# New SBUF layouts for the turned probabilities, a new order of the softmax sums' row, and a reordered start of an attention and two-MLP kernel

**Trace summary.** The page is one execution under the profiler, slowest core; times in us unless marked ns, Lnnn a source line. Parts: engine busy times, 40 slices in busy tenths (PEclk is TensorE's granted clock), DMA queues, the critical chain, the costliest instruction groups (busy, mean ns, idle before and its releaser), DMA issues.

```text
span 2580.1 us, 34545 instructions
## 1 busy us (share of the span) xinstructions
PE 2528.9 (98%) x11352; PEld 2113.9 (82%) x11352; DVE 2136.3 (83%) x2286; ACT 1721.3 (67%) x1983; POOL 164.9 (6%) x131
## 2 busy tenths in 40 slices
PE   6999999999999999999999999999999999999999
PEld 5778888887888888888888788888888888888887
DVE  6778888887888888878888788888888888878876
ACT  3757667766676667766676666767676667666666
POOL 5000000000000000000000000000000000000000
PEclk8999999999999999999999999999999999999999
DMA  6212422243222211232223422232112212232220
GB/s 201 46 46 53 82 45 45 45 59 75 45 45 46 65 37 37 44 66 37 37 37 45 65 37 37 37 59 51 37 37 52 58 37 37 45 65 37 33 37 9
DMA packets 208582, 129.23 MB, mean 50 GB/s; under 512 B 40352, under 2 KB 184992, under 8 KB 208544
## 3 DMA queue, kind: packets, MB, share of 16 engines
q1 hardware_dynamic: 207248, 125.20, 27.2%
q10 hardware_dynamic: 1296, 3.54, 0.3%
HBM read 42.07 MB, written 12.68 MB: 21 GB/s over the span
## 4 chain that ended last, share of the span: by engine, by line
PE 83%; SPq 6%; DMA 4%; DVE 3%; ACT 2%; issue 2%; ACTq 0%; DVEq 0%
PE sums L308 14%; PE sums L310 14%; PE sums L309 14%; PE h_bank L308 11%; PE h_bank L310 11%; PE h_bank L309 11%; SPq L230 6%; DMA pt_lo<-turned 3%; PE s_bank L308 3%; PE s_bank L310 2%; PE s_bank L309 2%; DVE pt_lo L814 1%; ACT relu L633 1%; ACT act_full L638 1%; ACT pt_hi L603 1%
## 5 line engine op out<-in xcount | busy, mean ns | idle before, releaser
L838 DVE TENSOR_TENSOR act_lo<-act_full,act_hi 128x1024 fp32r<-128x1024 f32 x768 | 1015.2, 1322 | 30.9 <-ACT act_hi L615 4.5
L845 DVE CAST act_hi<-act_full 128x1024 fp32r<-128x1024 f32 x764 | 541.0, 708 | 196.1 <-ACT act_full L638 126.3
L627 ACT ACTIVATE act_full<-h_bank 128x1024 f32<-128x1024 f32 x384 | 394.3, 1027 | 376.0 <-PE h_bank L310 321.9
L308 PE MATMUL h_bank<-in_hi,w_hi 128*128 128x512 f32 x1536 | 600.9, 391 | 10.3 <-DVE in_lo L834 9.3
L308 PE MATMUL sums<-act_hi,w_hi 128*128 128x512 f32 x1536 | 598.2, 389 | 2.4 <-ACT w_raw L649 1.3
L310 PE MATMUL sums<-act_lo,w_hi 128*128 128x512 f32 x1536 | 599.3, 390 | 0.0
L310 PE MATMUL h_bank<-in_lo,w_hi 128*128 128x512 f32 x1536 | 598.6, 390 | 0.0
L309 PE MATMUL h_bank<-in_hi,w_lo 128*128 128x512 f32 x1536 | 598.5, 390 | 0.0
L309 PE MATMUL sums<-act_hi,w_lo 128*128 128x512 f32 x1536 | 597.6, 389 | 0.0
L633 ACT ACTIVATE relu<-h_bank 128x1024 f32<-128x1024 f32 x384 | 392.5, 1022 | 121.4 <-PE h_bank L310 118.9
L638 ACT ACTIVATE act_full<-relu 128x1024 f32<-128x1024 f32 x384 | 407.3, 1061 | 10.6
(11 more groups left out here) (118 smaller groups left out, 1848.7 us busy)
## 6 DMA issues: line engine op xcount, KB each, us to landing
pt_lo<-turned SPq DMA_DIRECT2D x752, 96.0 KB
inv_b<-inv_row SPq DMA_DIRECT2D x48, 256.0 KB, 4.5
y_t<-w_raw SPq DMA_DIRECT2D x48, 256.0 KB, 4.3
q_raw<-q_t SPq DMA_DIRECT2D x46, 256.0 KB, 4.2
kv_late<-kv_t SPq DMA_DIRECT2D x12, 512.0 KB, 4.9
relu<-w_all SPq DMA_DIRECT2D x8, 256.0 KB, 5.3
probs<-kv_t SPq DMA_DIRECT2D x2, 512.0 KB, 10.5
turned<-kv_t ACTq DMA_DIRECT2D x2, 512.0 KB, 14.1
```

The lines of the kernel that those rows point to most:

```text
L308: nc.tensor.matmul(out, w_parts[0], m_parts[0], start=start, stop=False)
L627: nc.scalar.activation(act_full[:, p % 2, :], h_bank[p % 2][:, :], ACT.Gelu_apprx_sigmoid)\
L838: nc.vector.tensor_tensor(act_lo[p % 4][:, :], act_full[:, p % 2, :], act_hi[p % 4][:, :].bitcast(F32), ALU.subtract).then_inc(act_split, 1)
L845: nc.vector.tensor_copy(act_hi[p % 4][:, :], act_full[:, p % 2, :]).then_inc(act_hi_done, 1)
```

**Timings so far.**

| | us |
|---|---|
| median of 3 plain runs | 2566.37 (2564.61 to 2567.3) |
| profiled execution, whole | 2581.91 |
| its span | 2580.1 |
| TensorE matmuls busy | 2528.9 (98%) |
| VectorE busy | 2136.3 (83%) |
| ScalarE busy | 1721.3 (67%) |
| GpSimd busy | 164.9 (6%) |

**Reference program.**

```python
kv_pool = kv.reshape(B, H // 4, 4, W // 4, 4, C).mean(axis=(2, 4))
k = v = kv_pool.reshape(B, -1, C) @ w_sr          # 768 keys of 128
s = (q @ k.transpose(0, 2, 1)) / sqrt(C)
a = exp(s - s.max(-1)); a /= a.sum(-1) + 1e-9
x = (a @ v).reshape(24576, 128)
h = x @ moe_w_in;  x = (h * sigmoid(1.702 * h)) @ moe_w_out     # 2048 wide
h = x @ moe2_w_in; y = relu(h) ** 2 @ moe2_w_out                # 2048 wide
```

**Modification.** The turned probabilities get a layout in which what goes from one source group to one destination group is one contiguous row of 768 numbers in each partition; the readers of `pt_hi` and `pt_lo` see four groups of 128 tokens, 768 numbers apart. The reciprocals' row is ordered by partition first and subtile second. Queries 0 and 1 are loaded on SP behind keys and values, query 1 into `inv_b`; the fetch of tile 0's row waits until its low part is made. SP issues the load of query 3 behind the last weights. TensorE does tile 0's third transposes before tile 1's first scores and the fourth before the second. On VectorE `invert(0)` changes places with `early_max(1, 0)` and `next_max(2, 3)` moves up one pair; GpSimd makes query 2's low part one weight later; ScalarE makes query 0's high part two units later.

```diff
-        turned = sb("turned", [128, KB, SUB, 32])
-        pt_hi = sb("pt_hi", [128, KC, TOK], F32R)
-        pt_lo = sb("pt_lo", [128, KC, TOK], F32R)
+        turned = sb("turned", [128, GROUPS, KC, SUB, 32])
+        pt_hi = sb("pt_hi", [128, GROUPS, KC, SUB * 32], F32R)
+        pt_lo = sb("pt_lo", [128, GROUPS, KC, SUB * 32], F32R)
...
+        q_second = inv_b[:, :]
...
         def move(eng, i):
-            src = turned[32 * i:32 * i + 32, :, :, :].rearrange("p (c g) s u -> p c g (s u)", g=GROUPS)
             for g in range(GROUPS):
-                dst = pt_lo[32 * g:32 * g + 32, :, 128 * i:128 * i + 128].bitcast(F32)
-                eng.dma_start(dst, src[:, :, g, :]).then_inc(turned_in, 16)
+                dst = pt_lo[32 * g:32 * g + 32, i, :, :].bitcast(F32).rearrange("k c t -> k (c t)")
+                src = turned[32 * i:32 * i + 32, g, :, :, :].rearrange("k c s u -> k (c s u)")
+                eng.dma_start(dst, src).then_inc(turned_in, 16)
...
             def load_q(a):
-                sp.wait_ge(q_lo_done, 2 if isinstance(a, int) and a == 3 else a)
+                if not (isinstance(a, int) and a == 0):
+                    sp.wait_ge(q_lo_done, a)
...
-                sp.dma_start(inv_row[0, :].rearrange("(s p) -> p s", p=128), inv_sum[:, :],
-                             allow_slow_non_contiguous=True).then_inc(inv_out, 16)
+                sp.dma_start(inv_row[0, :].rearrange("(p s) -> p s", p=128), inv_sum[:, :]).then_inc(inv_out, 16)
 
             def fetch_inv(a):
+                if isinstance(a, int) and a == 0:
+                    sp.wait_ge(q_lo_done, 2)
...
-            load_q(1)
+            load_q(0)
+            sp.dma_start(q_second, q_t[:, TOK:2 * TOK]).then_inc(q_second_in, 16)
...
-            load_q(3)
             spread_inv(0)
             fetch_inv(0)
             for n in range(12, W_CHUNKS):
                 sp.wait_ge(w_lo_done, n - 7)
                 load_w(n)
+            load_q(3)
...
                 last = three_passes(yx_bank, (v_hi[batch][:, at], v_lo[batch][:, at]),
-                                    (pt_hi[:, c, :], pt_lo[:, c, :]), c == 0, c == KC - 1)
+                                    (pt_hi[:, :, c, :], pt_lo[:, :, c, :]), c == 0, c == KC - 1)
...
             early_turn(1)
+            early_turn(2)
             early_score(1, 0)
-            early_turn(2)
+            early_turn(3)
             early_score(1, 1)
-            early_turn(3)
...
-                if n == 5:
-                    act.dma_start(q_raw[:, :], q_t[:, 0:TOK]).then_inc(q_in, 16)
             act.dma_start(eye_sb, eye).then_inc(eye_in, 16)
             for u in range(KV_UNITS):
-                if u == 2:
+                if u == 4:
                     split_q_hi(0)
                 kv_hi(0, u)
-            split_q_hi(1)
+            split_second_q_hi()
...
-                nc.vector.transpose(turned[:, :, j, :],
-                                    probs[:, j, :].rearrange("p (b u) -> p b u", u=32)).then_inc(turned_done, 1)
+                nc.vector.transpose(turned[:, :, :, j, :],
+                                    probs[:, j, :].rearrange("p (c g u) -> p g c u", c=KC, g=GROUPS)).then_inc(turned_done, 1)
...
-                                        inv_b[:, :].rearrange("c (s i u) -> c i s u", s=SUB, u=32),
+                                        inv_b[:, :].rearrange("c (i u s) -> c i s u", s=SUB, u=32),
...
+            invert(0)
             early_max(1, 0)
-            invert(0)
...
             for p in range(PAIRS):
+                if p == 1:
+                    next_max(2, 3)
                 if p == 2:
-                    next_max(2, 3)
                     turn(2, 2)
                     turn(2, 3)
...
                 if n == 1:
                     split_q_lo(1)
-                if n == 5:
+                if n == 6:
                     split_q_lo(2)
```

More of the change, by code:

```diff
@@ L22 @@
 KC = KEYS // 128
-KB = KEYS // 32
 HALF_KEYS = KEYS // 2
@@ L129, in attention_mlp_mlp @@
         all_probs = probs[:, :, :].rearrange("p s k -> p (s k)")
-        all_turned = turned[:, :, :, :].rearrange("p b s u -> p (b s u)")
+        all_turned = turned[:, :, :, :, :].rearrange("p g c s u -> p (g c s u)")
         kv_slot = [relu[:, 0, :], relu[:, 1, :], w_raw[:, :], kv_late[:, :], act_full[:, 0, :], act_full[:, 1, :]]
@@ L144, in attention_mlp_mlp @@
         w_in = [sem(f"w_in{n}") for n in range(W_CHUNKS)]
+        q_second_in = sem("q_second_in")
         q_third_in = sem("q_third_in")
@@ L222, in of_subtile @@
         def of_subtile(part, j):
-            return part[:, :, :].rearrange("k c (i s u) -> k c i s u", s=SUB, u=32)[:, :, :, j, :]
+            return part[:, :, :, 32 * j:32 * j + 32].rearrange("k i c u -> k c i u")
         def move(eng, i):
-            src = turned[32 * i:32 * i + 32, :, :, :].rearrange("p (c g) s u -> p c g (s u)", g=GROUPS)
             for g in range(GROUPS):
-                dst = pt_lo[32 * g:32 * g + 32, :, 128 * i:128 * i + 128].bitcast(F32)
-                eng.dma_start(dst, src[:, :, g, :]).then_inc(turned_in, 16)
+                dst = pt_lo[32 * g:32 * g + 32, i, :, :].bitcast(F32).rearrange("k c t -> k (c t)")
+                src = turned[32 * i:32 * i + 32, g, :, :, :].rearrange("k c s u -> k (c s u)")
+                eng.dma_start(dst, src).then_inc(turned_in, 16)
         @block.sync
@@ L564, in _, with split_second_q_hi @@
         def _(act):
+            def split_second_q_hi():
+                act.wait_ge(q_second_in, 16)
+                nc.scalar.activation(q_parts(1)[0][:, :], q_second, ACT.Copy).then_inc(q_hi_done, 1)
             def split_third_q_hi():
@@ L570, in split_q_hi @@
             def split_q_hi(a):
-                if isinstance(a, int) and a < 2:
-                    act.wait_ge(q_in, 16 * (a + 1))
+                if isinstance(a, int) and a == 0:
+                    act.wait_ge(q_in, 16)
                 else:
-                    act.wait_ge(q_in, 16 * a)
+                    act.wait_ge(q_in, 16 * (a - 1))
                     act.wait_ge(scores_done, SUB * a)
@@ L602, in split_pt_hi @@
                     act.wait_ge(turned_in, MOVES * a)
-                nc.scalar.activation(pt_hi[:, c:c + 2, :], pt_lo[:, c:c + 2, :].bitcast(F32), ACT.Copy)\
+                nc.scalar.activation(pt_hi[:, :, c:c + 2, :], pt_lo[:, :, c:c + 2, :].bitcast(F32), ACT.Copy)\
                     .then_inc(pt_hi_done, 1)
@@ L808, in turn @@
                     positive(dve, turned_in, MOVES * (a - 1))
-                nc.vector.transpose(turned[:, :, j, :],
-                                    probs[:, j, :].rearrange("p (b u) -> p b u", u=32)).then_inc(turned_done, 1)
+                nc.vector.transpose(turned[:, :, :, j, :],
+                                    probs[:, j, :].rearrange("p (c g u) -> p g c u", c=KC, g=GROUPS)).then_inc(turned_done, 1)
             def split_pt_lo(a, c):
                 dve.wait_ge(pt_hi_done, KC // 2 * (a - 1) + c // 2 + 1)
-                nc.vector.tensor_tensor(pt_lo[:, c:c + 2, :], pt_lo[:, c:c + 2, :].bitcast(F32),
-                                        pt_hi[:, c:c + 2, :].bitcast(F32), ALU.subtract).then_inc(pt_lo_done, 1)
+                nc.vector.tensor_tensor(pt_lo[:, :, c:c + 2, :], pt_lo[:, :, c:c + 2, :].bitcast(F32),
+                                        pt_hi[:, :, c:c + 2, :].bitcast(F32), ALU.subtract).then_inc(pt_lo_done, 1)
             def split_early_lo(j):
@@ L988, in split_q_lo @@
                 pool.wait_ge(q_hi_done, a + 1)
-                raw = q_third if isinstance(a, int) and a == 2 else q_raw[:, :]
+                raw = {1: q_second, 2: q_third}.get(a, q_raw[:, :]) if isinstance(a, int) else q_raw[:, :]
                 nc.gpsimd.tensor_tensor(lo[:, :], raw, hi[:, :].bitcast(F32),
```

**After the run.** Run time went down by 0.70%.

| | before | after |
|---|---|---|
| median of plain runs, us | 2565.99 (4 runs) | 2547.94 (2547.21 to 2548.81, 4 runs) |
| profiled execution, us | 2581.91 | 2547.61 |

The ratio of the plain runs is 0.9930, with a 95% interval of 0.9913 to 0.9947: the change takes 18 us off, well beyond the 0.2% that can be told from nothing. The forecast was 2547.7. The profiled execution is now 0.3 us from the plain median, where it was 15.9 above it before. Rival B, which put the plain median at 2532, is out. Every median in this document leaves out the four executions on record that ran in a slow state (2850 to 9104 us).

A forecast was written before the change was run, and what follows sets the result against it. TensorE was taken as the bound, at 52.02 us a tile, with time lost in late tiles and the start. Gains of 0.75 + 0.8 + 5.7 + 1.9 + 19.0 + 6.05 = 34.2 from 2581.9 gave 2547.7 us; range 2530 to 2558.

The forecast's parts named there:

- Rival B: Plain runs lose as much to late moves as the profiled one, the 15.5 being overhead elsewhere: 2532 us, chance 0.18.
- case A: Whole kernel: all terms hold as summed, 2547.7 us, or 2542 to 2553 with bounds; chance 0.47.
- C: Reciprocals' row: 16 B runs land no sooner, being still a tiny write; 2553.4 us, chance 0.14.
- E: Value matmuls pay for each of four starts; at 10 ns a run 34.6 us, so 2582; chance 0.06.
- F: VectorE becomes the limit through the slower scaling; up to its bound no more than 2548.3 us; chance 0.05.
- D: Moves are not quicker, or are hidden anyway in plain runs; 9.2 us are left, so 2557; chance 0.10.
- Part 6: Moves of turned probabilities: quicker issue and landing end late tiles, -19.0 us in the loop, -3.0 and -3.05 in the third tile.
- part 3: Reciprocals' row in the start, 128 runs of 16 B: lands in 4.5 us, -5.7 us; no gain in later tiles.
- part 4: Start, tile 0's transposes ahead of tile 1's scores: values hidden by about 2 us behind the broadcast, gaining nothing.
- Parts 1 and 2: Start: query loads behind keys and values, -0.75 us; `invert(0)` ahead of `early_max(1, 0)`, -0.8 us.
- Part 5: VectorE, `next_max(2, 3)` one pair sooner: removes TensorE's waits of 1.08 and 0.83 us for exponentials, -1.9 us.
- Part 7: Readers of new layouts: cost 0; scaling at a 16 B step takes 0.69 us, bound 1.23, 0.5 later once.

The follow-up runs named there:

- row-behind experiment: Kernel before, with only the reciprocals' row issued behind the tile's 16 moves instead of ahead of them: median 2556.43 us, ratio 0.9949, profiled 2556.43.

**Why the prediction was right, and which of its steps were not.**

The time came out as forecast, to 0.2 us, and case A (as summed) holds. Of the cases, B is excluded by the plain median (2547.9, where it said 2532), C by a landing of 1.4 us, E by value matmuls that advance 0.23 us as before, in four runs each; F costs nothing in the loop. D said that the moves are not quicker. They are issued no quicker (10.07 us), and behind the new row the layout makes no difference; but the late tiles went, so its time did not come. The plain medians with each half alone, and in brackets the profiled time from the fourth scaling to the 46th, which the changes to the start don't touch:

| | moves new | moves old |
|---|---|---|
| row in 16 B runs | 2547.3 (2189.4) | 2547.5 (2189.4) |
| row in 4 B runs | 2557.0 (2189.5) | 2569.0 (2208.2): before, with its old start too |

**Part 6, the largest term, is right in size and has half of the cause.** Its claim that the new moves end the loss in the loop holds: behind the old row they take 18.65 us of it away, where 19.0 were forecast. Two of its steps failed. One is the way: issuing and moving get no quicker by the layout (0.59 us a move, not 0.4; data after 11.3 us, not 8). What carried the forecast was its own fallback, that 11.7 us would do too. The other is "So it is many small packets, not bytes", read off the DMA share and put down to the moves. Their 512-byte packets do no harm alone. The engines were full because the 512 writes of 4 bytes stood ahead of them, which the prediction did not see, so it did not see either that part 3 would bring the same gain. It took both, old row and old moves, to make TensorE wait; either half of the change ends that, and so does the old row behind the moves. Why moves of 3072-byte packets, also late behind the old row (up to 15.5 us), cost TensorE next to nothing stays open. The view that would have told it was at hand: the row's 8.6 us of landing lie over the moves in every tile, and part 3 took the row for a matter of the start only ("no gain there").

**The sizes inside part 6.** In the profiled execution the late tiles cost up to 25.5 us by the row-behind experiment; forecast were 19.0 + 6.05. In after the third tile gave 4.35 of 6.05, since the new wait at 129.07 takes 1.16 of it. The issue of a move was put at 0.4 and is 0.59: the row that it was taken from is a store to the chip's memory. By after, the loads and stores of the loop issue in 0.33 to 0.46 (medians), a copy inside SBUF in 0.59 to 0.61, with two dimensions or three, with 32 partitions or 128.

**Plain against profiled.** The prediction gave plain runs 3.5 + 6.05 = 9.5 us of loss to late moves. The row-behind experiment gives 12.9 where before takes 2569.35. In the first group, where before takes 2566, the change gained 18.05, and less the 9 that lie between row-behind and after, in different groups, this leaves 9. Why the profiled execution lost twice as much was not found out. After and all experiments have it within 2 us of their plain medians, but there it is one of the runs that the median is taken of, and in before it is not; so these runs don't tell whether the recording or the occasion made before's 2581.91.

**Part 3** was too small: 1.4 us to land (2.55 from issue to the fetch's issue, in place of 10.24) instead of 4.5. Of the 7.7 us gained there, 6.67 reach the first scaling, since the values are the later ones now. With the new moves in place the row is worth 9.65 in all. So part 4's sentence that the scaling waits for the broadcast, with the values hidden by 2 us, failed; its cost of 0 stood (0.3 in time with the old order). **Parts 1 and 2** brought the row 1.99 us forward, where 1.55 were forecast; the query's share, 0.9 by its experiment against 0.75, is within the noise.

**Part 5** was half: 0.9 in time, near the noise, and 1.06 and 1.08 in the traces, of 1.9. The sum of both waits was taken, but the second hangs on another maximum.

**Part 7** was mis-sized. The scaling takes 1.07, not the 0.69 of its own row, and the start pays 2.15 us for it, where the prediction's other bound was 0.5. The rule of the Trainium skill (Vector Engine (DVE) Microarchitecture Reference, "The SBUF access granule: adjacent pairs"), which the prediction weighed and did not take, was the better: its 0.35 us a scaling is measured as 0.38.

**Not counted** was the clock. TensorE is not at 0.50 behind the first scaling in after, which spares some 1.5 us of matmul time, but the stretch there is only 0.40 shorter. Of the ten other traces with the new row, four have 3.4 us at 0.50 from 44 or 45 on, and their first to second scaling takes 33.3 to 34.4 us, as against 32.6 to 33.4 in the others.

**The luck in the total.** By the stretches, the way to the first scaling gained 1.4 more than forecast, the next one 0.4 and the end 1.0; the third tile gained 1.7 less, part 5 0.8 and the loop 0.2. These misses cancel to 0.1. That the total came out to 0.2 us is luck to that extent.

**What to carry to other kernels.**

When DMA engines are full and move few bytes, look also at what is in flight ahead of the late transfer, not only at the transfer itself: here 2 KB written in 4-byte pieces held up 1.5 MB. Write a small vector so that each partition's numbers are contiguous in memory, or issue it behind the transfers that someone waits for. And when a change has two halves that touch the same symptom, run each half alone; the total fits many stories, and here either half was enough.

**What the runs showed of the hardware beyond that.**

- A row of 512 floats, written from 128 partitions, lands in 8.3 to 8.6 us as 512 runs of 4 B and in 1.4 as 128 runs of 16 B.
- Its 4-byte writes raise the engine time of the moves' packets behind them from 6.0 us a tile to between 8.2 and 15.7 (all tiles but the third), with packets of 512 B; with 3072 B it is 6.4 alone, and 7.8 to 10.9 in the kernel with the old row.
- SBUF to SBUF, 1.5 MB in packets of 512 or 3072 B: DMA share 0.60 or 0.65, the same within what matters. Issuing takes 0.59 to 0.61 us a DMA, with 96 KB or 384 KB.
- A VectorE operand that is read at a step of 16 B costs 1.07 instead of 0.69 us for 512 elements; a value matmul advances in 0.23 us with its operand in four runs of 128 columns as with one of 512.
